# Scores on two 64-row tiles, the mask kept in PSUM beside the channel sums, second channel products in pairs

## The edit

From the fourth unit on (`ROW_TILES_FROM = 3`) a score is a product over its own 40 rows, and the two groups of heads alternate, so that successive products are on different row halves and write to different banks. k then needs no zeros beside it: the two halves of `k_in[0]` become the two buffers. The products of `delta` alternate between the groups as well. The mask stays in PSUM for the second batch too, in columns of bank `h2_ps[2]` that the channel sums don't use; VectorE reads it there only while that bank isn't written, for which there are two new waits, a changed order of the tiles in `channel_out`, and, in the first quarter, two successive `channel_out` together. The last unit of a batch no longer loads `kn_in`.

```diff
-        mask_ps = h2_ps[2][:, 0:L]
+        mask_ps = h2_ps[MASK_BANK][:, DM:DM + L]
...
-        def k_buffer(u):
-            return 1 if u < NC and u % 2 else 0
...
             def k_chunk(u):
-                users = k_users(u)
-                if len(users) > 1:
-                    sp.wait_ge(s_ready, 2 * (users[-2] + 1))
+                if u >= 2:
+                    last_user = ROW_TILES_FROM - 1 - (ROW_TILES_FROM - 1) % 2 if ROW_TILES_FROM <= u < ROW_TILES_FROM + 2 else u - 2
+                    sp.wait_ge(s_ready, 2 * (last_user + 1))
                 for g in range(2):
-                    sp.dma_start(k_in[k_buffer(u)][64 * g:64 * g + D, g, :],
-                                 kT[u, g]).then_inc(k_loaded[k_buffer(u)], 16)
+                    if u < ROW_TILES_FROM:
+                        sp.dma_start(k_in[u % 2][64 * g:64 * g + D, g, :], kT[u, g]).then_inc(k_loaded[u % 2], 16)
+                    else:
+                        sp.dma_start(k_in[0][64 * g:64 * g + D, u % 2, :], kT[u, g]
+                                     ).then_inc(k_half_loaded[u % 2], 16)
...
+                if u > NC + 1:
+                    dve.wait_ge(mask_quiet, u - NC - 1)
...
-                            scalar=A_col[:, col:col + 1], in1=mask_ps if u <= NC else mask_sb[:], op0=ALU.add, op1=ALU.min)
+                            scalar=A_col[:, col:col + 1], in1=mask_ps, op0=ALU.add, op1=ALU.min)
...
-                        dve.wait_ge(s_ready, w + 1)
+                        dve.wait_ge(s_ready, 2 * u + 2 if u >= ROW_TILES_FROM else w + 1)
...
+                    else:
+                        pe.wait_ge(k_half_loaded[k], 32 * ((u - ROW_TILES_FROM) // 2 + 1))
+                        pe.wait_ge(prob_ready, 2 * u)
                         for j in range(HG):
-                            last = pe.matmul(s_ps[g][:, tile_cols(j)], k_in[k_buffer(u)][:, g, tile_cols(j)],
-                                             q_in[k][:, tile_cols(j)], start=True, stop=True)
-                        last.then_inc(s_ready, 1)
+                            for g in range(2):
+                                r = slice(64 * g, 64 * g + D)
+                                last = pe.matmul(s_ps[g][:, tile_cols(j)], k_in[0][r, k, tile_cols(j)],
+                                                 q_in[k][r, tile_cols(j)], start=True, stop=True)
+                                if j == HG - 1:
+                                    last.then_inc(s_ready, 1)
...
-                    for h in range(H):
+                    for h in (range(H) if u < ROW_TILES_FROM else [g * HG + j for j in range(HG) for g in range(2)]):
...
             def channel_out(q, fs):
+                with_mask = q == 0 and fs[0] <= 2 * (NC - 2) + 1
+                if with_mask and fs[0] % 2 == 0:
+                    pe.wait_ge(expo_ready, 2 * (NC + 2 + fs[0] // 2))
...
-                for t in range(TT):
+                order = [MASK_BANK] + [t for t in range(TT) if t != MASK_BANK] if with_mask else range(TT)
+                for at, t in enumerate(order):
...
+                        elif with_mask and t == MASK_BANK and f % 2 == 1:
+                            last.then_inc(mask_quiet, 1)
...
                 for i in range(STEPS):
+                    early = q == 0 and i % 2 == 1 and LAG < i < FT - 1
+                    if early:
+                        channel_out(q, (i - LAG,))
                     if i < FT:
                         channel_hidden(q, i)
...
-                    if LAG <= i < FT:
+                    if LAG <= i < FT and not early:
                         channel_out(q, (i - LAG,))
```

More of the change, by code:

```diff
@@ L69 @@
 OUT_AT = {11: (0,), 12: (1, 2)}
+ROW_TILES_FROM = 3
+MASK_BANK = 2
 ROWS_PARTS = ((0, 1), (1, NC))
@@ L242, in build @@
         mask_ready = sem("mask_ready")
+        mask_quiet = sem("mask_quiet")
         ident_loaded = sem("ident_loaded")
@@ L247, in build @@
         k_loaded = [sem(f"k_loaded{k}") for k in range(2)]
+        k_half_loaded = [sem(f"k_half_loaded{k}") for k in range(2)]
         apart_zeroed = sem("apart_zeroed")
@@ L357, in y_waits, with kn_users @@
                 eng.wait_ge(y_ready, y_made(v))
-        def k_buffer(u):
-            return 1 if u < NC and u % 2 else 0
-        def k_users(u):
-            return [x for x in range(u + 1) if k_buffer(x) == k_buffer(u)]
+        def kn_users(u):
+            return [x for x in range(u % 2, u + 1, 2) if x % NC < NC - 1]
         def used_h(eng, n):
@@ L449, in kn_chunk @@
                 t0 = (u % NC) * L
-                if u >= 2:
-                    full(sp, ("delta", u - 2 if (u - 2) % NC < NC - 1 else u - 3))
+                users = kn_users(u)
+                if len(users) > 1:
+                    full(sp, ("delta", users[-2]))
                 sp.dma_start(kn_in[u % 2][:], kn[u // NC, t0:t0 + L, :]).then_inc(kn_loaded[u % 2], 16)
@@ L458, in chunk @@
                 q_chunk(u)
-                kn_chunk(u)
+                if u % NC < NC - 1:
+                    kn_chunk(u)
                 v_chunk(u)
@@ L1199, in attention @@
                     pe.wait_ge(q_loaded[k], 32 * (u // 2 + 1))
[L1200 to L1204, removed]
-                        for j in range(HG):
-                            last = pe.matmul(s_ps[g][:, tile_cols(j)], k_in[k_buffer(u)][:, g, tile_cols(j)],
-                                             q_in[k][:, tile_cols(j)], start=True, stop=True)
-                        last.then_inc(s_ready, 1)
+                    if u < ROW_TILES_FROM:
+                        pe.wait_ge(k_loaded[k], 32 * (u // 2 + 1))
+                        for g in range(2):
+                            w = 2 * u + g
+                            if w >= 2:
+                                pe.wait_ge(prob_ready, w - 1)
+                            for j in range(HG):
+                                last = pe.matmul(s_ps[g][:, tile_cols(j)], k_in[k][:, g, tile_cols(j)],
+                                                 q_in[k][:, tile_cols(j)], start=True, stop=True)
+                            last.then_inc(s_ready, 1)
+                    else:
+                        pe.wait_ge(k_half_loaded[k], 32 * ((u - ROW_TILES_FROM) // 2 + 1))
+                        pe.wait_ge(prob_ready, 2 * u)
+                        for j in range(HG):
+                            for g in range(2):
+                                r = slice(64 * g, 64 * g + D)
+                                last = pe.matmul(s_ps[g][:, tile_cols(j)], k_in[0][r, k, tile_cols(j)],
+                                                 q_in[k][r, tile_cols(j)], start=True, stop=True)
+                                if j == HG - 1:
+                                    last.then_inc(s_ready, 1)
                 if n < NC - 1:
@@ L1212, in attention @@
                     pe.wait_ge(wv_ready, with_next(u))
-                    pe.wait_ge(kn_loaded[k], 16 * (u // 2 + 1))
-                    for h in range(H):
+                    pe.wait_ge(kn_loaded[k], 16 * len(kn_users(u)))
+                    for h in (range(H) if u < ROW_TILES_FROM else [g * HG + j for j in range(HG) for g in range(2)]):
                         g, j = divmod(h, HG)
@@ L1305, in channel_out @@
                             last.then_inc(h2_full, 1)
-                        elif t == TT - 1:
+                        elif at == TT - 1:
                             last.then_inc(ch2_done, 1)
+                        elif with_mask and t == MASK_BANK and f % 2 == 1:
+                            last.then_inc(mask_quiet, 1)
             def turn(q, t):
```

## The computation

```python
# attention, per token t
m_new = max(f_gate[t] + m, i_gate[t])
f_stab, i_stab = exp(f_gate[t] + m - m_new), exp(i_gate[t] - m_new)
C = f_stab * C + i_stab * outer(v[t], k[t]);  n = f_stab * n + i_stab * k[t]
y[t] = sigmoid(o_gate[t]) * (C @ q[t]) / max(abs(n @ q[t]), 1)
# token and channel MLP, x is 768 x 320 per batch
u = x + (relu(x.T @ w_tok1) @ w_tok2).T
x = u + relu(u @ w_ch1) @ w_ch2          # 320 -> 1536 -> 320
# gated block
gate = sigmoid(causal_conv5(x, conv_w))
out = (gate * (x @ w_val)) @ w_out
```

## The kernel as it stood

| what | value |
|---|---|
| time, median of 3 runs | 286.63 us |
| time of the profiled execution | 286.87 us |
| its span | 285.1 us |
| TensorE matmuls (PE) | 265.6 us, 93% of the span |
| VectorE (DVE) | 176.0 us, 62% |
| ScalarE (ACT) | 115.4 us, 40% |
| GpSimd (POOL) | 82.6 us, 29% |
| TensorE on the chain that ended last | 79% |
| scores, L1206, 192 matmul records | 27.8 us busy, 305 ns each |
| granted TensorE clock, mean | 0.988 |

### One profiled run, no edit

How to read it: one execution, slowest core, us unless ns; L and a number is a source line. 1 busy time by engine, 2 the same in 40 slices (tenths; PEclk the granted TensorE clock), 3 DMA queues, 4 the chain that set the end, 5 groups by cost and what they waited for, 6 DMA issues and landing times.

```text
span 285.1 us, 5217 instructions
## 1 busy us (share of the span) xinstructions
PE 265.6 (93%) x1974; PEld 247.4 (87%) x1974; DVE 176.0 (62%) x398; ACT 115.4 (40%) x214; POOL 82.6 (29%) x99
## 2 busy tenths in 40 slices
PE   0579899989999999999999999999999999999995
PEld 0478688679899999999999997899999999999884
DVE  7988977586878568534876302635763058663482
ACT  2653654497534432435343233331232342222532
POOL 4424597804753553156004000000040000040300
PEclk9968999999999999999999999999999999999999
DMA  7599997654854243220000020000000100000012
GB/s 218 152 298 327 313 267 226 231 174 125 234 161 126 75 135 92 85 69 3 0 0 2 0 70 2 0 0 2 0 0 2 69 0 3 0 2 0 24 46 71
DMA packets 26289, 25.70 MB, mean 90 GB/s; under 512 B 13976, under 2 KB 22008, under 8 KB 26264
## 3 DMA queue, kind: packets, MB, share of 16 engines
q1 hardware_dynamic: 21976, 18.72, 22.3%
q10 hardware_dynamic: 4288, 6.64, 7.2%
HBM read 23.34 MB, written 2.02 MB: 89 GB/s over the span
## 4 chain that ended last, share of the span: by engine, by line
PE 79%; issue 5%; DVE 5%; POOL 3%; ACT 3%; ACTq 0%; POOLq 0%; DVEq 0%
PE shared L1168 30%; PE h_ps L1302 22%; PE s_ps L1206 5%; PE hv_ps L1187 3%; PE hv_ps L1191 2%; PE h_ps L1240 2%; PE s_ps L1240 2%; PE shared L1267 2%; DVE prob L927 2%; POOL qs L597 1%; PE shared L1227 1%; PE shared L1217 1%; PE shared L1314 1%; PE shared L1252 1%; PE shared L1418 1%
## 5 line engine op out<-in xcount | busy, mean ns | idle before, releaser
L1101 DVE SCALAR_TENSOR_TENSOR h_lo<-shared,h_hi 128x384 fp32r<-128x384 f32 x48 | 26.4, 557 | 40.6 <-ACT h_hi L818 40.5
L1302 PE MATMUL h_ps<-ch_hi,h_hi 128*128 128x320 f32 x144 | 45.4, 315 | 0.0
L1302 PE MATMUL h_ps<-ch_hi,h_lo 128*128 128x320 f32 x144 | 44.5, 309 | 0.0
L1302 PE MATMUL h_ps<-ch_lo,h_hi 128*128 128x320 f32 x144 | 44.3, 308 | 0.0
L818 ACT ACTIVATE h_hi<-shared 128x384 fp32r<-128x384 f32 x48 | 23.0, 488 | 52.2 <-PE shared L1168 49.2
L1168 PE MATMUL shared<-u_hi,ch_hi 128*128 128x384 f32 x96 | 33.1, 345 | 0.4 <-DVE h_lo L1101 0.3
L1168 PE MATMUL shared<-u_lo,ch_hi 128*128 128x384 f32 x96 | 32.6, 339 | 0.0
L1168 PE MATMUL shared<-u_hi,ch_lo 128*128 128x384 f32 x96 | 32.5, 339 | 0.0
L1206 PE MATMUL s_ps<-q_in,k_in 128*128 128x128 f32 x192 | 27.8, 305 | 3.0 <-DMA q_in<-qT 3.0
L1206 PEld LDWEIGHTS s_ps<-q_in,k_in 128*128 128x128 f32 x192 | 25.8, 215 | 5.2 <-DMA q_in<-qT 3.4
L1036 DVE SCALAR_TENSOR_TENSOR gate<-x,conv_sb,gate 128x384 f32<-128x384 f32 x44 | 27.5, 635 | 2.2 <-ACT gate L842 1.2
(11 more groups left out here) (183 smaller groups left out, 559.4 us busy)
## 6 DMA issues: line engine op xcount, KB each, us to landing
G_all<-G_scratch SPq DMA_DIRECT2D x11, 512.0 KB, 5.3
o_sig<-on ACTq DMA_DIRECT2D x2, 960.0 KB, 6.2
k_in<-kT SPq DMA_DIRECT2D x24, 80.0 KB
q_in<-qT SPq DMA_DIRECT2D x24, 80.0 KB
kn_in<-kn SPq DMA_DIRECT2D x12, 160.0 KB, 4.2
v_in<-vn SPq DMA_DIRECT2D x12, 160.0 KB, 4.9
stage<-ch ACTq DMA_DIRECT2D x3, 640.0 KB, 4.3
out<-o_sb SPq DMA_DIRECT2D x12, 160.0 KB, 1.8
```

What stands on the lines that cost most here:

```text
L1101: took(dve.scalar_tensor_tensor(out=h_lo[i % 3][:], in0=ps_of(key)[:, 0:T], scalar=0.0, in1=h_hi[i % 3][:].bitcast(F32), op0=ALU.max, op1= ...
L1302: last = pe.matmul(h2_ps[t][:, 0:DM], a[:, tile_cols(t)], w[:, f, :], start=(f == 0 and n == 0), stop=(f == FT - 1 and n == 2))
```

## Measured

Change in run time: -1.4%.

The changed kernel takes 283.41 us (median of 4 runs, 282.99 to 283.67), beside 286.71 us for the kernel before on the same chip: a ratio of 0.986 with a 95% interval of 0.983 to 0.989. It is 1.4% faster. The forecast was 280.4 us in a range of 278.6 to 283.6 us. Run again on another chip, the changed kernel took 282.71 us beside 287.38 us, a ratio of 0.9834 (0.9818 to 0.9851). Some executions run in a slower state at a lower granted clock; the times and ratios here leave them out (two of twelve for the row halves in turn, one of twelve for the mask's part alone), and the one trace taken of such an execution, that of the row halves in turn, is read only where its clock was full.

A forecast was written before the change was run, and what follows sets the result against it. TensorE was taken to bound the second batch: 6.0 us from scores plus 1.0 us from the state's growth less 0.6 us for drains gives 6.4 us saved; first batch net nothing. Forecast 280.4 us, range 278.6 to 283.6 us.

The forecast's parts named there:

- The second batch, forecast at 6.4 us less: Second batch, bounded by TensorE: 6.0 us from scores plus 1.0 us from the state's growth, less 0.6 us for draining.
- The scores: Score products of the second batch: overlapping row halves save about 1.0 us a unit, 6.0 us for six units.
- the growth of the state: Products growing the state, second batch: alternated, they may save 0.2 us in each of five units, 1.0 us.
- the 0.6 us for drains: Second batch on TensorE: 0.6 us taken off the saving for draining between kinds of tile.
- The first batch, forecast at nothing: First batch: 1.5 us gained in units four to six against 1.5 us from the late k, net nothing.
- 1.5 us of gain: First batch, units four to six: 0.5 us saved in each, since VectorE still has both products after the last score.
- 1.5 us of delay: First batch, fourth unit: k's load issues about 5 us later, so its scores start perhaps 1.5 us later.
- The mask should cost nothing.: Mask and reordered channel products: no cost, as new waits fall where exponents or slices before have long been done.
- The rival that was named: Row halves do not overlap, scores save nothing, late load costs 1.5 us: 288.0 us; chance of slower 0.07.

## Review

### Why the prediction was right, and where its sum was too large

The prediction was faster, 280.4 us with a range of 278.6 to 283.6 us, and 283.41 us was measured. The direction and the mechanism in the second batch held. The size did not: the gain was 3.3 us where 6.3 us was forecast (4.7 us in a repeat on another chip), and the time lies only 0.2 us inside the upper end of the range, where chance decides.

- **The main cause.** The gain is cheaper scores in the second batch, where TensorE is the limit. The starts of a unit's sixteen score records span 1.09 us instead of 1.98 us. Of this 0.89 us the overlap of the two row halves gives 0.55 us: with the same products, but four on one half and then four on the other, the starts span 1.64 us. The other 0.34 us comes without the overlap. From the first product of the channel MLP, behind the first batch's attention, to the end of the span the kernel before takes 219.7 us, the version with the halves in turn 217.0 us, and the changed kernel 214.1 us. In whole kernels that is 287.44 us in turn, 287.38 us before and 282.71 us changed, on one chip; more of that difference of 4.7 us than the 2.9 us of the second batch is not shown to be overlap, since the first batch varies.
- **The second batch, forecast at 6.4 us less.** By the two traces all that follows the first batch gave 5.6 us. The scores gave 0.89 us a unit where 1.0 was taken, and the growth of the state 0.10 us where 0.2 was taken; the 0.6 us for drains is not shown as a cost of its own. Six of the first and five of the second make 5.8 us. That this is near 5.6 us is in part luck: the first unit got only 0.12 us shorter, because TensorE then waited twice for VectorE (0.39 and 0.46 us), and the second got 1.70 us shorter, of which 0.7 us is the mask's part, since that alone in the kernel before shortened the unit by as much.
- **The first batch, forecast at nothing.** The forecast set 1.5 us of gain, 0.5 us in each of three units, against 1.5 us of delay, because the late load of k would hold up the fourth unit's scores. In the two traces the batch lost 1.90 us, and neither step went as described. The gain in the fourth unit became a wait: the growth of its state needs a product of GpSimd, which came at the same time in both kernels, so it started at 34.19 us after 34.21 us before. The scores behind the late k were not late either, 31.95 us after 32.19 us. The loss came one unit later. TensorE's granted clock was 0.57 instead of 1.00 from 36 to 40 us, the fourth unit's values took 1.5 us longer for it, and the fifth unit's scores started 1.69 us later; VectorE waited for these scores. The late load did work as a queue: the decay rows behind k went out 3.6 us later, and VectorE waited 1.71 us for them, so they might have held the fifth unit too. How the 1.90 us divides between late data and the half clock stays open, and so does what made the clock fall: it fell in all seven traces of versions with the late load, and in two of seven without it. The late load put into the kernel before costs 1.3 us (0.3 to 2.3), about as forecast. Taking it out of the changed kernel gave 0.9819 of the time before, and row halves in the second batch only gave 0.9824, against 0.9834 for the changed kernel, none of which can be told apart. So a net of about nothing is not ruled out in the mean, but for other reasons than those given.
- **"The mask should cost nothing."** As a cost this was right: alone it makes 0.998 (0.9956 to 1.0003). But I treated it as a side matter, and without it and the pairs the rest of the change is a loss of 2.25%, 293.72 us against 287.38 us. With the mask in SBUF an exponent reads both its tensors there and is held up by GpSimd: 739 ns in the mean instead of 340 ns, up to 3.28 us for one. The same rows were in the trace of the kernel before, 480 ns in the mean and 1.66 us at most where the median was 341 ns. I looked at the median and not at the mean, and did not ask whether the collision would get worse once the loads came earlier and TensorE went faster.
- **The rival that was named**, row halves that do not overlap, so that nothing is saved on scores, with 288.0 us: a version built without the overlap took 287.44 us. That the price comes near is luck, since this version does save on scores, 0.34 us a unit, and is 2.8 us shorter than before in what follows the first batch; its first batch takes that back.

### What to carry to other kernels

When an engine that bounds a stretch is made faster, look for operations elsewhere whose mean lies far above their median: they can be collisions hidden by slack, and the change may use up that slack. Here they turned a gain of 1.7% into a loss of 2.3% until one input was moved out of SBUF. Where products use less than half of the array's rows, alternate them between the halves and write to different banks; here the alternation gave 0.55 of the 0.89 us that a unit's scores got shorter, and the split without it left the whole kernel at the time of before. A wait put on one load in an in-order queue is a wait on every load behind it, so follow the whole queue and not only the buffer that is guarded.

### What the runs showed of the hardware that I had not expected

- A float32 score over 40 rows on one half, not alternated, starts its records 0.103 us apart (1.64 us for 16), against 0.124 us over 128 rows. Alternated it is 0.068 us, gaps to the neighbours included. So in these streams the product over fewer rows was cheaper even without alternating.
- The same VectorE operation on 128x128 takes 340 ns with one tensor in PSUM and 739 ns in the mean with both in SBUF beside a busy GpSimd. In the one unit that was read, GpSimd's own operations were hardly longer for it (1.53 us against 1.57 us for a split of 128x640), so VectorE bore the collision.
- TensorE's granted clock fell behind the third unit of the first batch in nine of fourteen traces, with scores of either height and with the load of k early or late, for a few microseconds. Ahead of it TensorE had stood 1.07 and 0.67 us in the changed kernel, 1.75 us in its repeat, 2.88 us with the decay rows issued ahead of the weights, and 2.52 us with full-height scores and an early k; with waits of 0.60 and 0.66 us in the fastest run with the early k it stayed at 1.00. What follows the first batch takes 214.1 to 214.2 us in seven traces of versions with alternated halves, so their runs differ in the first batch: one and the same program, that with the early k, took between 280.93 and 283.34 us.
